# Loading q and k as 32x32 blocks and turning them on VectorE in place of TensorE

### What is the reference?

```python
scores = scale * q @ k.T                          # per head, scale = 1/8
thresh = max(scores, axis=-1) - tau
attn   = softmax(where(scores >= thresh, scores, -1e9))
x      = attn @ v                                 # then heads side by side: (2304, 512)
u      = ((x @ w1) * (x @ w2)) @ w3 @ w_out       # 512 -> 1024 -> 1024 -> 512
h      = u @ w_in                                 # 512 -> 2048
out    = (h * sigmoid(h)) @ w_out2                # 2048 -> 512
```

### What was edited?

q and k of a head are loaded by four transfers into one tile `qk_blk` [128, 576]: q on partitions 0 to 63 and k on 64 to 127, with block (j, i) of 32 rows and 32 columns put at partitions 32i and columns 32j, not yet turned inside, so every contiguous piece is 32 elements (128 bytes). One VectorE transpose, which turns each 32x32 block in place, gives `qk_t` with the head dimension on the partitions. ScalarE writes its high part to `k_st[:, odd, 1]`, GpSimd its low part to `k_st[:, odd, 0]`. Four transfers then place the parts: first the two of q to `q_st`, and, once these have landed, the two of k to where q's parts lay. The jobs `q`, `k` and `qk` are gone, with their evictions; GpSimd's subtraction for a head moves to slot 0 of the head before it; the dense jobs are spread 1.5, 1.5, 0, 1.5, 1.5 over the five slots of a head in place of 1, 1, 0, 2, 2; at the start the loads of w_out come after the placing.

```diff
@@ -143,8 +144,8 @@
     k_st, _ = place("k_st", [P, 2, 2, S], F32R)
     v_st, _ = place("v_st", [P, 2, NT, 2 * D], F32R)
     v_raw, _ = place("v_raw", [P, NT, D], F32)
-    qk_nat, _ = place("qk_nat", [P, 2, NT, 2 * D], F32R)
-    qk_raw = qk_nat[:, :, :, :].bitcast(F32)
+    qk_blk, _ = place("qk_blk", [P, S], F32)
+    qk_t, _ = place("qk_t", [P, S], F32)
     p_rem, _ = place("p_rem", [P, 4, 2 * REM], F32R)
     pv_tmp, _ = place("pv_tmp", [P, 2, HALF], F32)
     wi_hi, e = place("wi_hi", [P, KX, FF2], F32R, D0)
...
@@ -209,12 +211,6 @@
         room, done, todo = 0.0, 0, dense_jobs() if b != 0 else []
         for s in plan:
             h, t = divmod(s, NT)
-            if s == -FIRST:
-                plan[s] += [("q", 0), ("k", 0), ("qk", 0)]
-            if t == 0 and (b < B - 1 or h + 1 < H):
-                plan[s] += [("q", h + 1)]
-            if t == 1 and s > 0 and (b < B - 1 or h + 1 < H):
-                plan[s] += [("k", h + 1), ("qk", h + 1)]
             if t == 2 and h >= 1:
                 plan[s] += [("pv", h - 1, 0), ("pv", h - 1, 1)]
             room += ROOM[t]
@@ -224,12 +220,10 @@
             if b == 0 and s in W34_SLOTS:
                 i, step = divmod(W34_SLOTS.index(s), 4)
                 plan[s].append((("w3t", i, 0), ("w3t", i, 1), ("w34", i, 0), ("w34", i, 1))[step])
-            if t == 1 and len(plan[s]) > 2:
-                plan[s][1], plan[s][2] = plan[s][2], plan[s][1]
         assert not todo, todo
         return plan
 
-    ROOM = (1.0, 1.0, 0.0, 2.0, 2.0)
+    ROOM = (1.5, 1.5, 0.0, 1.5, 1.5)
     LOOP = 1
     TAIL = B
     plans = {0: plan_window(0), LOOP: plan_window(1), B - 1: plan_window(B - 1)}
...
@@ -330,15 +321,16 @@
 
 
     def sp_until(sp, *waits):
-        wait_aside(sp, (cleared, 2), *waits)
+        wait_aside(sp, (cleared, 1), *waits)
 
     def sp_load_qk(sp, g):
 
         for n, src in enumerate((q_rows, k_rows)):
             head = one_head(src, g)
-            sp.dma_start(qk_raw[:, n, 0:FULL, D:2 * D],
-                         head[0:FULL * P].rearrange("(t p) d -> p t d", p=P)).then_inc(qk_landed[n], 16)
-            sp.dma_start(qk_raw[0:REM, n, FULL, D:2 * D], head[FULL * P:S]).then_inc(qk_landed[n], 16)
+            for i in range(2):
+                row = n * D + i * SQ
+                sp.dma_start(qk_blk[row:row + SQ, :].rearrange("p (j c) -> p j c", c=SQ),
+                             head[:, i * SQ:(i + 1) * SQ].rearrange("(j p) c -> p j c", p=SQ)).then_inc(qk_landed, 16)
 
     def sp_load_v(sp, g, odd):
 
@@ -349,12 +341,19 @@
             sp.dma_start(v_raw[half * REM:(half + 1) * REM, FULL, :],
                          head[FULL * P:S]).then_inc(v_landed[odd], 16)
 
+    def sp_place_q(sp, b, h):
+
+        odd, g = h % 2, b * H + h
+        sp_until(sp, (qk_hi_made, g + 1), (qk_lo_made, g + 1))
+        sp.dma_start(q_st[0:D, odd, 0:S].bitcast(F32), k_st[0:D, odd, 1, :].bitcast(F32)).then_inc(q_placed[odd], 16)
+        sp.dma_start(q_st[D:P, odd, 0:S].bitcast(F32), k_st[0:D, odd, 0, :].bitcast(F32)).then_inc(q_placed[odd], 16)
+
     def sp_swap_k(sp, b, h):
 
         odd = h % 2
-        sp_until(sp, *read(b, *head_jobs(h)))
+        sp_until(sp, (q_placed[odd], 32 * (b * (H // 2) + h // 2 + 1)))
+        sp.dma_start(k_st[0:D, odd, 0, :].bitcast(F32), k_st[D:P, odd, 1, :].bitcast(F32)).then_inc(k_swapped[odd], 16)
         sp.dma_start(k_st[0:D, odd, 1, :].bitcast(F32), k_st[D:P, odd, 0, :].bitcast(F32)).then_inc(k_swapped[odd], 16)
-        sp.dma_start(k_st[D:P, odd, 1, :].bitcast(F32), k_st[0:D, odd, 0, :].bitcast(F32)).then_inc(k_swapped[odd], 16)
 
     def sp_store_u(sp, batch, half, m):
 
@@ -375,15 +374,15 @@
 
     def sp_start(sp):
 
-        sp.wait_ge(cleared, 2)
+        sp.wait_ge(cleared, 1)
         sp_load_qk(sp, 0)
         sp.dma_start(tau_sb[:, :], tau.partition_broadcast(P).rearrange("p a b -> p (a b)")).then_inc(tau_landed, 16)
         sp_load_v(sp, 0, 0)
-        sp_load_wo(sp, 0)
-        wait_all(sp, ready(0, *head_jobs(0)))
+        sp.wait_ge(qk_turned, 1)
+        sp_load_qk(sp, 1)
+        sp_place_q(sp, 0, 0)
         sp_swap_k(sp, 0, 0)
-        sp_load_qk(sp, 1)
-        for n in range(1, 4):
+        for n in range(4):
             sp_load_wo(sp, n)
         sp_load_w3(sp, 0)
         for n in range(2 * KX - 2):
@@ -407,10 +406,11 @@
                     sp.dma_start(w2_raw[:, n % KX, :], w2[n % KX * P:(n % KX + 1) * P, :]).then_inc(w_landed[n], 16)
             if t == 1 and s > 0 and head_there(b, h + 1):
                 if head_there(b, h + 2):
-                    sp_until(sp, *ready(b, *head_jobs(h + 1)))
+                    sp_until(sp, (qk_turned, b * H + h + 2))
                     sp_load_qk(sp, b * H + h + 2)
+                sp_place_q(sp, b, h + 1)
+            if t == 2 and s > 0 and head_there(b, h + 1):
                 sp_swap_k(sp, b, h + 1)
-            if t == 2 and s > 0 and head_there(b, h + 1):
                 if h > 0:
 
                     sp_until(sp, *ready(b, ("pv", h - 1, 0), ("pv", h - 1, 1)))
@@ -491,17 +491,7 @@
         since(pe, bank_free[bank], n - 1)
         acc = acc_ps[:, bank, :]
         kind, i, m = (job + (0,))[:3]
-        if kind in ("q", "k"):
-
-            pe.wait_ge(qk_hi_made, 2 * (b * H + i) + 1 + (kind == "k"))
-            pe.wait_ge(qk_lo_made, 2 * (b * H + i) + 1 + (kind == "k"))
-            for t in range(FULL):
-                last = nc.tensor.transpose(acc[:, t * P:(t + 1) * P], qk_nat[:, "qk".index(kind), t, :].bitcast(F32), ident[:, :])
-        elif kind == "qk":
-
-            for n in range(2):
-                last = nc.tensor.transpose(acc[:, n * P:(n + 1) * P], qk_nat[:, n, FULL, :].bitcast(F32), ident[:, :])
-        elif kind == "pv":
+        if kind == "pv":
 
 
             g = b * H + i
@@ -612,10 +602,12 @@
             last.then_inc(o_ready, 1)
 
 
-    def act_split_qk(act, g, n):
-
-        act.wait_ge(qk_landed[n], 32 * (g + 1))
-        nc.scalar.copy(qk_nat[:, n, :, 0:D], qk_raw[:, n, :, D:2 * D]).then_inc(qk_hi_made, 1)
+    def act_split_qk(act, b, h):
+
+        g = b * H + h
+        act.wait_ge(qk_turned, g + 1)
+        since(act, scores_ready, (g - 1) * NT)
+        nc.scalar.copy(k_st[:, h % 2, 1, :], qk_t[:, :]).then_inc(qk_hi_made, 1)
 
     def w_piece(n):
 
@@ -663,16 +655,7 @@
         if kind == "b":
             return
         act.wait_ge(job_ready[bank], n)
-        if kind == "q":
-            since(act, scores_ready, (b * H + i - 1) * NT)
-            nc.scalar.copy(q_st[:, odd, 0:FULL * P], acc[:, :]).then_inc(bank_free[bank], 1)
-        elif kind == "k":
-            since(act, k_swapped[odd], 32 * (b * (H // 2) + i // 2))
-            nc.scalar.copy(k_st[:, odd, 0, 0:FULL * P], acc[:, :]).then_inc(bank_free[bank], 1)
-        elif kind == "qk":
-            nc.scalar.copy(q_st[:, odd, FULL * P:S], acc[:, 0:REM])
-            nc.scalar.copy(k_st[:, odd, 0, FULL * P:S], acc[:, P:P + REM]).then_inc(bank_free[bank], 1)
-        elif kind == "pv":
+        if kind == "pv":
 
             to, of = (slice(D, P), slice(0, D)) if odd else (slice(0, D), slice(D, P))
 
...
@@ -731,8 +713,8 @@
             if sums and tile_there(b, s - 2):
                 act_pt_hi(act, b, s - 2)
             late = act_jobs(act, b, others if sums else jobs[1:], late)
-            if t in (3, 4) and head_there(b, h + 2):
-                act_split_qk(act, b * H + h + 2, t - 3)
+            if t == 4 and head_there(b, h + 2):
+                act_split_qk(act, b, h + 2)
             if t == 1 and head_there(b, h):
                 act_split_v(act, b, h)
             if s in X_SLOTS:
...
@@ -891,8 +872,17 @@
             cols = slice(m * DM // 2, (m + 1) * DM // 2)
             nc.vector.tensor_tensor(w34_lo[:, i, cols], acc[:, 0:DM // 2], w34_hi[:, i, cols].bitcast(F32), ALU.subtract).then_inc(bank_free[bank], 1)
 
+    def dve_turn_qk(dve, g):
+
+        dve.wait_ge(qk_landed, 64 * (g + 1))
+        since(dve, qk_lo_made, g)
+        nc.vector.transpose(qk_t[:, :], qk_blk[:, :]).then_inc(qk_turned, 1)
+
     def dve_window(dve, b):
         for s, jobs in slots(b).items():
+            h, t = divmod(s, NT)
+            if s == -FIRST:
+                dve_turn_qk(dve, 0)
             sums, others = split_jobs(jobs)
             if tile_there(b, s):
                 dve_mask(dve, b, s)
@@ -910,6 +900,8 @@
                 dve_pt_lo(dve, b, s - 2)
             for job in others:
                 dve_job(dve, b, job)
+            if t == 3 and head_there(b, h + 2):
+                dve_turn_qk(dve, b * H + h + 2)
             if key_of(b) == 0 and s in WO_SLOTS:
                 n = WO_SLOTS.index(s)
                 dve.wait_ge(wo_hi_made, n + 1)
@@ -943,9 +935,9 @@
             nc.vector.tensor_copy(o_sb[:, tt, :], (tr_ps, trem_ps)[tt][:, :]).then_inc(o_copied, 1)
 
 
-    def pool_split_qk(pool, g, n):
-        pool.wait_ge(qk_hi_made, 2 * g + n + 1)
```

(17 more changed lines are left out.)

### What did one profiled run look like?

The page is one execution under the profiler, slowest core; times in us unless marked ns, Lnnn a source line. Parts: engine busy times, 40 slices in busy tenths (PEclk is TensorE's granted clock), DMA queues, the critical chain, the costliest instruction groups (busy, mean ns, idle before and its releaser), DMA issues.

```text
span 1139.9 us, 23297 instructions
## 1 busy us (share of the span) xinstructions
PE 1072.0 (94%) x7680; PEld 1013.6 (89%) x7680; DVE 584.6 (51%) x1480; ACT 532.7 (47%) x1223; POOL 551.2 (48%) x869
## 2 busy tenths in 40 slices
PE   4888886999999999999999899999999999999998
PEld 3877775999998999999999899989899898998997
DVE  3767777787876868778778541162121121121220
ACT  4665656665656656666566451332142241231320
POOL 4555557665656656666556421382241341332421
PEclk9999998999999999999999999999999999999999
DMA  7312322112121212121211030501001001001000
GB/s 248 83 46 72 84 53 60 34 43 60 38 55 41 54 48 56 38 65 29 64 40 42 22 148 22 194 13 37 10 28 37 9 28 37 9 28 37 0 19 19
DMA packets 84323, 58.41 MB, mean 51 GB/s; under 512 B 63488, under 2 KB 72192, under 8 KB 83712
## 3 DMA queue, kind: packets, MB, share of 16 engines
q1 hardware_dynamic: 84224, 57.17, 18.0%
HBM read 38.27 MB, written 9.44 MB: 42 GB/s over the span
## 4 chain that ended last, share of the span: by engine, by line
PE 52%; POOL 1%; issue 1%; DVE 1%; ACT 1%; DMA 0%; POOLq 0%; SPq 0%
PE sc_ps L593 16%; PE tr_ps L610 9%; PE trem_ps L610 9%; PE acc_ps L532 8%; PE acc_ps L544 4%; PE sc_ps L469 2%; PE acc_ps L517 2%; PE tr_ps L485 1%; PE acc_ps L499 1%; POOL g_lo L1026 0%; DMA wi_raw<-in_moe_w_in_dram 0%; PE trem_ps L487 0%; POOL wo_hi L1024 0%; POOL x_lo L996 0%; DVE pt_lo L859 0%
## 5 line engine op out<-in xcount | busy, mean ns | idle before, releaser
L1026 POOL TENSOR_TENSOR g_lo<-gate,g_hi 128x256 fp32r<-128x256 f32 x144 | 108.0, 752 | 244.7 <-ACT g_hi L798 244.6
L963 POOL TENSOR_SCALAR prob<-prob,row_inv,p_add 128x576 f32<-128x576 f32 (+1 forms) x160 | 132.4, 827 | 155.9 <-DVE row_inv L853 155.2
L789 ACT ACTIVATE sig<-sc_ps 128x256 f32<-128x256 f32 x144 | 55.3, 384 | 256.7 <-PE sc_ps L593 256.7
L532 PE MATMUL acc_ps<-x_hi,w_hi 128*128 128x288 f32 x512 | 156.4, 305 | 7.4 <-POOL x_lo L996 4.4
L593 PE MATMUL sc_ps<-u_hi,wi_hi 128*128 128x256 f32 x576 | 162.0, 281 | 1.3 <-DVE gate L934 1.3
L593 PE MATMUL sc_ps<-u_lo,wi_hi 128*128 128x256 f32 x576 | 161.6, 281 | 0.0
L593 PE MATMUL sc_ps<-u_hi,wi_lo 128*128 128x256 f32 x576 | 161.3, 280 | 0.0
L532 PE MATMUL acc_ps<-x_hi,w_lo 128*128 128x288 f32 x512 | 150.8, 295 | 0.0
L532 PE MATMUL acc_ps<-x_lo,w_hi 128*128 128x288 f32 x512 | 150.8, 294 | 0.0
L838 DVE SCALAR_TENSOR_TENSOR prob<-sc_ps,thr_bias,prob 128x576 f32<-128x576 f32 (+1 forms) x160 | 129.5, 810 | 22.3 <-ACT prob L637 16.8
L934 DVE TENSOR_TENSOR gate<-sc_ps,sig 128x256 f32<-128x256 f32 x144 | 61.0, 424 | 142.5 <-ACT sig L789 142.4
(11 more groups left out here) (105 smaller groups left out, 2700.7 us busy)
## 6 DMA issues: line engine op xcount, KB each, us to landing
k_st<-k_st SPq DMA_DIRECT2D x64, 144.0 KB, 2.5
u_dram<-u_sb SPq DMA_DIRECT2D x32, 144.0 KB, 1.8
u_raw<-u_dram SPq DMA_DIRECT2D x9, 512.0 KB, 3.9
out_dram<-o_sb SPq DMA_DIRECT2D x18, 256.0 KB, 2.0
qk_nat<-in_q_dram SPq DMA_DIRECT2D x32, 128.0 KB, 2.2
qk_nat<-in_k_dram SPq DMA_DIRECT2D x32, 128.0 KB, 2.4
v_raw<-in_v_dram SPq DMA_DIRECT2D x32, 128.0 KB, 2.2
w_row<-in_moe_w_dram SPq DMA_DIRECT2D x8, 512.0 KB, 3.6
```

Of the source, the lines that this page charges most:

```text
L532: last = nc.tensor.matmul(acc[:, 0:HALF], w[:, kt, m * P:(m + 1) * P], x[:, kt, cols], start=(kt == 0 and w is hi and x is x_hi), stop=(kt ...
L963: nc.gpsimd.tensor_scalar(p, p, row_inv[0:m, s % 2:s % 2 + 1], p_add[0:m, :], ALU.mult, ALU.add).then_inc(normed, 1)
L1026: nc.gpsimd.tensor_tensor(g_lo[:, m, :], gate[:, m % 2, :], g_hi[:, m, :].bitcast(F32), ALU.subtract).then_inc(g_lo_made, 1)
```

### What were the times without the change?

| what | value |
|---|---|
| time, median of three runs | 1146.13 us (1143.68 to 1146.48) |
| span of the profiled execution | 1139.9 us |
| TensorE matmul, busy | 1072.0 us, 94% |
| TensorE weight load, busy | 1013.6 us, 89% |
| VectorE busy | 584.6 us, 51% |
| ScalarE busy | 532.7 us, 47% |
| GpSimd busy | 551.2 us, 48% |
| share of the main DMA queue in 16 engines' span | 18.0% |

### What happened to the run time?

Slower: a run takes 1.1% more time than it did.

The changed kernel takes 1156.15 us (median of 8 runs, 1150.09 to 1161.88) against 1143.99 us of the kernel before (8 runs): a ratio of 1.0111, interval 1.0084 to 1.0138. It is 12 us slower; forecast were 1121 us.

The account below looks back on a forecast made before the run. TensorE was taken to set the pace in the three dense windows, with VectorE next. 1146.1 - 34 (transposes) + 9 (stalls and placing) - 4 (first window) + 4 (start) = 1121 us, range 1106 to 1140.

Parts of the forecast that it names:

- the time of the missing transposes: TensorE, dense windows: q and k transposes leave the chain, 1.48 us per head, 34 us over 23 heads; period 18.38 to 16.9.
- slots with one job leave TensorE less work than VectorE: Dense windows: stalls expected in such slots; with the placing, 0.4 us per head taken back, 9 us in all.
- VectorE's load: Dense windows: VectorE becomes the next limit, busy 14.4 us of a head, with the turn 15.2 us of 16.9.
- The turn of q and k on VectorE: VectorE, each head: one turn of 128x576 should cost 0.75 to 0.81 us, about what other passes over 576 elements do.
- The 1.6 us that the prediction estimated for the subtraction: GpSimd, each head: one subtraction over 576 columns takes about 1.6 us, scaled from 0.877 us for 320.
- The placing: Second limit: subtraction and two transfer rounds, about 9 us against about three slots of 3.4 us; tight.
- The other way to a loss: 128-byte pieces and two placing rounds land 2 us late for 31 heads: about 1174 us; slower by over 0.3%: chance 0.08.
- The start: Before the first scores: a second hop of transfers and later weights cost about 4 us.
- The 4 us that the first window was to give back: First window, VectorE and ScalarE loop: ScalarE loses four evictions and one split per head, 0.5 us per head, 4 us gained.

### Why was the prediction wrong?

The kernel became 12 us slower (1156.15 us against 1143.99) where 23 to 25 us of gain were forecast, 1121 us. Two steps failed. One made the kernel slower: the new spread of the dense jobs. The other is the larger part of the miss: with the old spread back the kernel still took 1142.8 us, 22 us above the forecast, because the time of the missing transposes did not come off the period.

**The main cause is the new spread of the dense jobs.** The change moves one dense job of each head from slot 3 to slot 1: jobs are whole, so the five slots get 1, 2, 0, 1, 2 of the ordinary ones in place of 1, 1, 0, 2, 2. With the spread of before put back in the changed kernel and nothing else, it took 1142.8 us, 1.0007 times the kernel before with an interval that holds 1 (0.999 to 1.0025): the whole difference goes with the spread, at nearly the same mean granted clock (0.985 against 0.983). The new spread alone, put into the kernel before, made that 34 us slower (1175.47 us), at the clock of before (0.990). In both kernels with the new spread the chain leaves TensorE after the second dense job of slot 1: VectorE must form the product of that job before it can mask the next tile, so its later work comes late, and the slots after it have too few dense jobs to cover that. TensorE then stands before the transposes until VectorE has read the last ones out of the one PSUM bank (`pt_lo`): 26.3 us of such waits between 200 and 640 us in the changed kernel, 10.6 us in it with the old spread, 23.0 us in the kernel before with the new spread, 5.6 us in the kernel before. Their sum is a sign and not the price: the kernel with the old spread and the earlier placing had 23.7 us of them and took 1143.2 us. The prediction did say that slots with one job leave TensorE less work than VectorE, but put 0.4 us per head on it together with the placing, and never went through the slots with the jobs where the change puts them. This is the step that gave the wrong sign.

**The gain was taken as a subtraction from TensorE's period.** TensorE was on the chain all through a head, so its ten transposes of q and k were counted in full, 34 us. Two things were wrong. The term itself: 1.48 us per head counted 518.90 to 519.36 us, which belongs to the transposes of the probabilities of the last tile, and left out the two transposes of the remainders, which come only behind the next dense job. The timeline of the kernel before:

```profile
518.86 0.43 PE L485 MATMUL tr_ps<-ident,prob 64*128 64x64 f32 x4
...
521.36 0.38 PE L503 MATMUL acc_ps<-ident,qk_nat 128*128 128x128 f32 x2
```

In the chain of waits the parts of q, k and the remainders are 0.44, 0.58 and 0.22 us, 1.24 us in all, 28.5 us over 23 heads and not 34. The other is the loop under it: an engine that always works hides how little slack the next loop has. With its transposes of q and k gone, TensorE comes sooner to those of the probabilities and meets a bank that ScalarE (high part) and VectorE (low part) have not read yet: 10.6 us of such waits with the old spread against 5.6 us before. With the old spread back, 24 heads took 6.3 us less than before (452.8 against 459.0 us), 0.26 us per head. The best run, with the old spread, the placing moved one slot ahead and the GpSimd subtraction shortened from 576 to 64 columns, got 13.2 us, 0.55 us per head. The rest did not appear in any run. The head with the most u jobs, one in four, takes 19.3 to 19.5 us (heads 13, 21 and 29) in all of the runs with the old spread, against 19.7 before, and waits for the transpose bank; that this loop alone holds the rest is the reading of the trace, and was not tested with a second bank.

**VectorE's load was named as the next limit, and it was not.** The turn of q and k on VectorE costs 0.76 us, as forecast (0.75 to 0.81). Cut to 32 columns in the changed kernel, which would be worth 20 us over 31 heads if VectorE's load set the time, it gave nothing back (1154.35 us, ratio 1.0118 against 1.0111). With the old spread this was not tried. VectorE's busy share, 104.15 of 130 us (200 to 330 us), says little where order and latency set the loop.

**A hold of VectorE by GpSimd was left out of the account.** GpSimd's subtraction of a head became one operation of 1.43 us in place of two of 0.88 us, and while it runs VectorE's `thr_bias`, the threshold that ScalarE's exponential needs, cannot end: 1.29 us in place of 0.20. It does not explain why the kernel became slower. The mean of `thr_bias` was 518 ns before and is 560 ns after; and with the subtraction cut to 64 columns the changed kernel took 1148.26 us, 7.9 us less, but its waits for the transpose bank (26.4 us) and its ordinary heads (18.7 us) stayed as they were, while the runs' mean clock was 0.989 in place of 0.983. It does matter once the spread no longer sets the loop: in the kernel with the old spread and the earlier placing, where that mean was 540 ns against 265 without the move, the same cut gave back 10 to 11 us (1143.2 to 1133.31 us). There it hid the gain of the earlier placing. The 1.6 us that the prediction estimated for the subtraction were near enough; that it holds another engine was readable before the change, in those 518 ns. The Trainium skill, SBUF — State Buffer, Who interferes with whom, says that a VectorE instruction with two SBUF inputs contends with a GpSimd instruction that reads SBUF, and calls the contention an exclusive lock in which the order of issue decides who is blocked; the trace agrees, as `thr_bias` started 0.16 us after the subtraction and ended 0.02 us after it.

**The placing was priced about right.** It was called tight, and it is: with the old spread 5.8 us of waits for it between 200 and 640 us. Placing q ahead of the next head's load, with nothing else changed, took 2.1 us off (1142.8 to 1140.7 us). The other way to a loss that the prediction named, 128-byte pieces and late keys at 2 us a head, did not come: 72 KB in such pieces land in 2.3 to 2.4 us, as 128 KB in larger ones did (2.2 and 2.4). The Trainium skill, DMA: Bandwidth & Descriptors, Why small descriptors are slow (HBM only), names a fixed overhead for each packet. Here the queue's share rose from 18.0% to 23.0%, but the bytes rose too, from 57.17 to 66.61 MB, with the placing of q, so no run shows that overhead by itself; and no wait of TensorE listed between 200 and 640 us is for these loads.

**The start was priced about right, too; the first window was not shown to give anything back.** The second round of transfers puts the first scores from 11.96 to 16.21 us, 4.25 us for 4 forecast. The 4 us that the first window was to give back are hardly seen: the changed kernel was 4.9 us behind at the end of head 1 and 4.1 us at the end of head 8. With the old spread, which leaves the first window as it is, it was 8.0 us behind at head 8, so a single execution does not settle such a difference.

**What stays open.** The changed kernel's runs spread more, 1150.09 to 1161.88 us, and the time goes with the mean granted clock of TensorE, 0.989 in the shortest and 0.976 in the longest; the profiled execution of before has 0.995. From 170 to 200 us the mean granted clock is 0.69 in the changed kernel and 0.83 before, that is, part of the stretch at the lower of the two levels, 1.2 GHz. So part of the loss may be the clock. An estimate from these runs: 0.013 of the mean clock goes with 11.8 us within the changed kernel; the runs with the old spread average 0.985 where the kernel before has 0.990, which would make some 5 of the 22 us that are still missing there. Whether the idle start or the longer waits bring the lower clock on was not taken apart.

### What carries over to other kernels?

When a change takes work from the engine that paces a loop, walk the slots once more with the work where it will then be, and look for the next loop (here transposes, high part, low part, and the bank free again); its slack is the most that can be gained. A line of a plan that seems to be mere balancing, like the shares of jobs per slot, is a change of its own: put alone into the kernel before it cost 34 us, and it should be tried and timed apart. Where two engines hold each other up, the moment at which an operation runs matters as well as its length: the same subtraction left `thr_bias` at 265 ns in one slot and at 540 ns in the slot before.

### What did the runs show of the hardware?

- A GpSimd `tensor_tensor` over 576 columns (1.43 us) holds a VectorE operation on two columns with two SBUF inputs for its whole rest: 1.29 us in place of 0.20. The row maximum of PSUM and the mask with one SBUF tensor keep their 0.75 and 0.82 us under GpSimd operations (528.95 and 528.20 us of the changed kernel).
- The VectorE transpose in 32x32 blocks takes 0.76 us for 128x576 fp32, as much as the other passes over as many columns.
- Issuing one transfer occupies SyncE for 0.4 to 0.6 us in most cases, so that the four of a load and the first of q's placing take 2.6 us in order (260.15 to 262.73 us with the old spread), as much as a whole transfer takes to land.
